# The third part's minimum folded with the other two in one accumulating instruction of VectorE

**Profiler page.** The page is one execution under the profiler, slowest core; times in us unless marked ns, Lnnn a source line. Parts: engine busy times, 40 slices in busy tenths (PEclk is TensorE's granted clock), DMA queues, the critical chain, the costliest instruction groups (busy, mean ns, idle before and its releaser), DMA issues.

```text
span 1232.0 us, 20089 instructions
## 1 busy us (share of the span) xinstructions
PE 1222.2 (99%) x7649; PEld 1127.6 (92%) x7649; DVE 810.5 (66%) x1722; ACT 589.2 (48%) x1228; POOL 663.3 (54%) x547
## 2 busy tenths in 40 slices
PE   8999999999999999999999999999999999999999
PEld 7999999999999899999989989999998998998998
DVE  7999999986877236776476375375375376476444
ACT  7999999844444244444353243243243243243221
POOL 6688888728976485554254254264264254254220
DMA  6777777401111421222221221221221221222112
GB/s 169 114 122 120 128 121 121 96 18 35 53 52 52 137 87 35 85 69 68 57 83 52 68 86 52 69 86 52 69 86 52 69 79 59 69 69 69 52 35 94
DMA packets 98832, 95.26 MB, mean 77 GB/s; under 512 B 14512, under 2 KB 73200, under 8 KB 98736
## 3 DMA queue, kind: packets, MB, share of 16 engines
q1 hardware_dynamic: 98416, 93.63, 30.8%
q10 hardware_dynamic: 320, 0.34, 0.1%
HBM read 88.47 MB, written 2.40 MB: 74 GB/s over the span
## 4 chain that ended last, share of the span: by engine, by line
PE 93%; ACT 5%; issue 1%; DVE 0%; DMA 0%; ACTq 0%
PE bank L1330 15%; PE bank L1332 14%; PE bank L1331 14%; PE bank L1572 11%; PE bank L1573 11%; PE bank L1574 11%; PE bank L1210 5%; PE bank L1183 4%; PE bank L1223 3%; PE bank L1224 3%; ACT probs L1686 2%; ACT pT_hi L1600 2%; PE bank L1296 1%; PE bank L1298 1%; PE bank L1297 1%; ACT k_st L1625 1%
## 5 line engine op out<-in xcount | busy, mean ns | idle before, releaser
L2275 DVE TENSOR_TENSOR c<-bank,c 128x256 f32<-128x256 f32 (+1 forms) x448 | 197.3, 456 | 281.8 <-PE bank L1332 275.3
L1114 POOL TENSOR_TENSOR w_lo<-w_raw,w_hi 128x512 fp32r<-128x512 f32 x128 | 163.7, 1300 | 287.9 <-ACT w_hi L1600 287.9
L1573 PE MATMUL bank<-w_lo,h_hi 128*128 128x512 f32 x578 | 225.2, 390 | 0.0
L1572 PE MATMUL bank<-w_hi,h_hi 128*128 128x512 f32 x578 | 225.1, 390 | 0.0
L1574 PE MATMUL bank<-w_hi,h_lo 128*128 128x512 f32 x578 | 224.4, 388 | 0.0
L1885 ACT ACTIVATE h_hi<-c 128x256 fp32r<-128x256 f32 (+1 forms) x256 | 112.5, 445 | 160.4 <-DVE c L2275 160.1
L1574 PEld LDWEIGHTS bank<-w_hi,h_lo 128*128 128x128 f32 x578 | 108.5, 188 | 22.9
L1600 ACT ACTIVATE c<-bank 128x256 f32<-128x256 f32 (+1 forms) x64 | 26.3, 410 | 214.9 <-PE bank L1332 214.9
L1572 PEld LDWEIGHTS bank<-w_hi,h_hi 128*128 128x128 f32 x578 | 108.6, 188 | 20.8
L1573 PEld LDWEIGHTS bank<-w_lo,h_hi 128*128 128x128 f32 x578 | 108.6, 188 | 20.0
L2038 DVE TENSOR_REDUCE part_min<-bank 128x1 f32<-128x288 f32 (+2 forms) x216 | 108.6, 552 | 21.1 <-PE bank L1224 19.5
(11 more groups left out here) (224 smaller groups left out, 3192.3 us busy)
## 6 DMA issues: line engine op xcount, KB each, us to landing
w_raw<-in_moe_w SPq DMA_DIRECT2D x64, 512.0 KB, 3.6
w_raw<-in_moe_w SPq DMA_DIRECT2D x64, 256.0 KB, 3.1
q_raw<-in_q SPq DMA_DIRECT2D x30, 288.0 KB, 4.8
k_raw<-in_k SPq DMA_DIRECT2D x30, 288.0 KB, 9.1
v_raw<-in_v SPq DMA_DIRECT2D x16, 288.0 KB
wo_raw<-in_moe_w_out SPq DMA_DIRECT2D x12, 384.0 KB, 3.4
gv_raw<-in_moe_w_gate SPq DMA_DIRECT2D x12, 256.0 KB, 3.0
gv_raw<-in_moe_w_val SPq DMA_DIRECT2D x12, 256.0 KB, 3.4
```

Of the source, the lines that this page charges most:

```text
L1114: ins = nc.gpsimd.tensor_tensor(w2_lo[:, u % 2, c], w2_raw[:, c], f32(w2_hi[:, u % 2, c]), ALU.subtract)
L1572: nc.tensor.matmul(dst, hh, wh, start=(first and c == 0), stop=False)
L1573: nc.tensor.matmul(dst, hh, wl, start=False, stop=False)
L2275: nc.vector.tensor_tensor(dst[:, 0:w], bank[:, (u + b) % 3, 0:w], other[:, 0:w], ALU.add).then_inc(done, 1)
```

**Timings so far.**

| What | Before |
|---|---|
| median of three runs | 1233.9 us |
| the profiled execution's own time | 1233.8 us |
| its span | 1232.0 us |
| busy over the span: PE, DVE, ACT, POOL | 99%, 66%, 48%, 54% |
| busy in 120 to 150 us (of 30.00): PE, PEld, DVE, ACT | 29.56, 27.43, 27.54, 27.45 us |
| L2038, minima of the parts, x216 | 552 ns mean, 108.6 us busy |
| granted clock of TensorE in 120 to 150 us | 1.00 |

**Task.**

```python
batch, n_heads, seq, head_dim = (2, 8, 1152, 64)
...
q_pool = q.reshape(B, H, S // factor, factor, D).mean(axis=3)
scores = scale * np.matmul(q_pool, k.transpose(0, 1, 3, 2))
scores = scores - np.max(scores, axis=-1, keepdims=True)
attn = np.exp(scores)
attn = attn / (np.sum(attn, axis=-1, keepdims=True) + 1e-09)
return np.matmul(attn, v).astype(np.float32)
...
gate = 1.0 / (1.0 + np.exp(-(x @ w_gate)))
return (gate * (x @ w_val) @ w_out)            # first block of experts
...
out += P[:, e:e + 1] * (np.maximum(x @ w1[e], 0.0) @ w2[e])   # second block, 8 experts
```

**Change tried.** The first two parts are reduced as before. For the third, a `tensor_scalar` compares each of its 480 elements with the minima of the first two parts (two per-partition scalars from SBUF), writes the 480 results to a new tile `least_of`, which nothing reads, and gives the least of them as its accumulated output into `nmax`. The least of three `part_min` columns is not taken any more. The wait for the minima just written now stands ahead of the instruction over the third part, and the sum for the denominators, in the two tiles of a pair that have it, stands ahead of it too.

```diff
-                ("part_min", [PARTS, QT, NKB], F32),
+                ("part_min", [PARTS, QT, 2], F32),
...
+                ("least_of", [PARTS, SCORE_KEYS[3] - SCORE_KEYS[2]], F32)])
...
-                for j in range(NKB):
+                for j in range(2):
                     dve.wait_ge(s_ready, 3 * g + j + 1)
                     nc.vector.tensor_reduce(part_min[:, t, j:j + 1], scores(j), AX.X, ALU.min).then_inc(min_done, 1)
+                dve.wait_ge(s_ready, 3 * g + 3)
                 if i == COMMON + 1:
                     denominators(2 * pair, 0)
                 if i == 0 and pair >= 1:
                     denominators(2 * pair - 1, 1)
-                dve.wait_ge(min_done, 3 * g + 3)
-                nc.vector.tensor_reduce(nmax[:, t:t + 1], part_min[:, t], AX.X, ALU.min).then_inc(nmax_done, 1)
+                dve.wait_ge(min_done, 2 * g + 2)
+                nc.vector.tensor_scalar(least_of[:], scores(2), part_min[:, t, 0:1], part_min[:, t, 1:2], ALU.min, ALU.min,
+                                        accum_out=nmax[:, t:t + 1]).then_inc(nmax_done, 1)
```

More of the change, by code:

```diff
@@ L180, in build @@
             o_all = allocate(s, [(f"o_all{n}", [PARTS, QLEN], F32) for n in range(ORING)])
-            o_other, r_rows, part_min, nmax, den, rcol, split_scale = allocate(s, [
+            o_other, r_rows, part_min, nmax, den, rcol, split_scale, least_of = allocate(s, [
                 ("o_other", [PARTS, QLEN], F32),
                 ("r_rows", [PARTS, QLEN], F32),
-                ("part_min", [PARTS, QT, NKB], F32),
+                ("part_min", [PARTS, QT, 2], F32),
                 ("nmax", [PARTS, QT], F32),
@@ L187, in build @@
                 ("rcol", [PARTS, 2, QT], F32),
-                ("split_scale", [PARTS, 2], F32)])
+                ("split_scale", [PARTS, 2], F32),
+                ("least_of", [PARTS, SCORE_KEYS[3] - SCORE_KEYS[2]], F32)])
         with ExitStack() as s:
```

**Predicted.** It took TensorE as the attention's bound (busy 29.56 of 30.00 us). Each bias 0.01 us earlier (worth almost nothing) to 0.07 later (0.03 us over 30 to 40 tiles, about 1 us) gave 1234.8 us, range 1232.4 to 1239.0.

**After the run.** Change in run time: +0.76%.

| What | Before | After |
|---|---|---|
| median, all runs beside each other | 1234.58 us (6 runs, 1233.75 to 1238.80) | 1244.49 us (6 runs, 1242.07 to 1246.91) |
| ratio to before, 95% interval | | 1.0076 (1.0064 to 1.0087) |
| the profiled execution's own time, its span | 1233.8, 1232.0 us | 1242.07, 1240.3 us |

The kernel became slower by 0.76%. That is 9.4 us of 1234.6 by the ratio, which is taken over all runs and is not the quotient of the two medians; the medians differ by 9.9 us. The forecast was 1234.8 us with a range up to 1239.0. The expert blocks take what they took (the matmuls of L1573, L1572 and L1574 of before have 225.2, 225.1 and 224.4 us busy, those of after 225.2, 225.1 and 224.4). The time is lost in the attention: from the start of the first tile's first minimum to that of the last tile's it takes 240.5 us before and 248.1 after.

A forecast was written before the change was run, and what follows sets the result against it.

The forecast's parts named there:

- the sum for the new instruction: Attention, end of second minimum to bias: 0.76 us before; after, 0.03 + 0.65 + 0.07 to 0.15 = 0.75 to 0.83 us.
- the change does not remove the last reduction for nothing: VectorE's third part: removing 156 ns and a 0.03 us gap costs the 0.08 us overlap, a gap and probably a read-out.
- the comparison costs what the reduction does, 0.65 us: VectorE's third part: the new comparison over 480 columns was assumed as long as the reduction, 0.65 us.
- the gap ahead of it is 0.03 us: VectorE, ahead of the third instruction: waiting for the second's result, it takes over the 0.03 us gap.
- the read-out adds 0.07 to 0.15 us: VectorE, after the comparison: the accumulated output probably needs its own instruction, as on ScalarE (190 ns, partly overlapped), adding 0.07 to 0.15 us.
- earlier is worth almost nothing: ScalarE's exponential: it follows the bias by 0.03 us and begins while ScalarE's copies still run, making that engine the next limit.
- later passes on "in part": ScalarE to TensorE: full where TensorE already waits, partial elsewhere; 0.03 us over some 30 to 40 of 72 tiles, about 1 us.
- The way named for the other side, slower: Scalar operands or read-out cost 0.1 us extra: nearly all 72 tiles lengthen by 0.07 us and more, about 1239 us; slower, 0.33.

**Why the prediction was wrong.**

The prediction forecast 1234.8 us, no change, with a range of 1232.4 to 1239.0. The kernel took 1244.49 us against 1234.58, 0.76% more (1.0064 to 1.0087). The main cause is that the bias of the exponentials comes 0.14 us later in most tiles, 1.82 us after the start of the first minimum instead of 1.68, and that this bias is a link of the loop that sets a tile's period (exponential, next scores, minima, bias). Dropping the least of three and its gap saves 0.19 us (0.16 + 0.03). Against that the third part's instruction loses its overlap of 0.08 us, stands behind a gap of 0.12 us and is about 0.12 us longer. With 9.4 us lost by the ratio, each 0.01 us of lateness cost about 0.67 us. What failed in the prediction is the sum for the new instruction, in two terms (2 and 3 below), and the price that it put on a late bias (6 and 7).

1. **That the change does not remove the last reduction for nothing: right.** It named three costs (lost overlap, gap, read-out) against the 156 ns and the 0.03 us ahead of them that are saved. All three are in the trace, though the read-out turned out to cost no time. With the wait for the second minimum alone added to the kernel before, the bias came 0.20 us later and the time was 1248.09 us (+0.95%), more than the whole change cost.

2. **That the comparison costs what the reduction does, 0.65 us: wrong, and the larger failed term.** It takes 777 ns. Of that, 60 ns belong to each of the two scalars from SBUF: over the same 480 columns the instruction took 657 ns with two constants, 718 with one scalar and 777 with two, and without accumulation 776. With the third part's minimum of the kernel before taken by the accumulating comparison with two scalars that were ready from the start, and the least of three still taken, the time was 1241.58 us (+0.65%); with constants in their place 1236.67 (+0.09%).

3. **That the gap ahead of it is 0.03 us: wrong.** It was read from the gap ahead of the least of three and is 0.12 us here. The changed code waits first for the scores, which are there already, and then for the second minimum, which blocks. With the same two waits in the other order the gap was 0.04 us, the bias 0.06 us late instead of 0.14, and the changed kernel took 1237.12 us, +0.24% instead of +0.76%. In the kernel before with the wait for the second minimum added, the same turn took the time from 1248.09 to 1241.53 us. The order of two waits was thus worth 0.5% of the changed kernel's time.

4. **That the read-out adds 0.07 to 0.15 us: wrong the other way.** It lasts 83 ns, but ends together with the comparison and adds nothing: over the same columns the comparison took as long with it as the reduction without. The sum from the end of the second minimum reads 0.12 + 0.78 + 0.00 = 0.90 us and not 0.75 to 0.83; before it was 0.76.

5. **That earlier is worth almost nothing: right.** With the least of three left out, and the bias 0.19 us earlier, the time was 1235.04 us against 1235.01 (ratio 0.9988 to 1.0006). The exponential then waits for ScalarE, which takes it up 0.11 us before its copies end, as in the kernel before, and VectorE is idle 25.1 us ahead of its first minima instead of 14.4. So a bias that comes up to 0.19 us earlier gains nothing beyond the interval, and no kernel that ran was faster than the kernel before by more than its interval.

6. **That later passes on "in part", counted as 30 to 40 tiles: too little.** Lateness of 0.12 to 0.20 us cost 8 to 12 us by the ratios, worth 57 to 67 tiles of the 71 that follow another. The slack is below 0.06 us, where a loss of 0.24% was already clear, and the traces let one read it: the exponential starts 0.035 us behind the bias when it waits for the bias alone. In the kernel before, the median is 0.048 us, and only 12 of 72 tiles lie under 0.04; in the changed kernel 60 do. So in the median tile of the kernel before, the bias had only about 0.01 us to spare against ScalarE's copies. The prediction saw that both limits lay close together, but priced only the early side by it.

7. **The way named for the other side, slower: right in kind, too small in size.** It had the two scalar operands or the read-out cost 0.1 us more than allowed, and gave 1239 us from 0.07 us on nearly all 72 tiles. By its own terms 0.1 us more on top of "0.01 us earlier to 0.07 us later" is 0.09 to 0.17 us, and that on 72 tiles is 6.5 to 12 us, about 1240 to 1246: the range left out the rival's own outcome. The scalars cost 0.12 us more than allowed, and the gap, whose growth it did not name, 0.09 more, less the 0.07 to 0.15 that the read-out did not take.

The rival that VectorE simply has more to do falls: 0.12 us of extra small reductions per tile, put behind the bias and not ahead of it, left the time at 1234.89 us (+0.09%, interval from 0 to 0.18%), with the bias as early as before, and in the changed kernel VectorE still stood idle 12.8 us ahead of its first minima at 63 tiles. What stays open is why a satisfied wait ahead of a blocking one costs 0.07 to 0.09 us and one behind it nothing.

**What to carry to other kernels.**

Before two instructions are fused, write down what the second one gave for free: here the last reduction let three independent ones overlap, and the fused form made the third depend on the second, which cost the overlap, a gap, and 60 ns for each scalar it reads. On a loop with little slack, first find out what removing the link entirely would give; here it was nothing, so an earlier bias had nothing to win and a later one much to lose. Where one VectorE instruction stands behind two waits, try the one that will block first and the one that is sure to be satisfied last, and look at the gap in the timeline: it paid in both kernels here, though the reason is not known.

**What the runs showed of the hardware.**

- A VectorE instruction over 128x480 from PSUM took 657 ns as a reduction, as a comparison with constants and as an accumulating comparison alike. Each per-partition scalar from SBUF added 60 ns (718, 777); with two, accumulation made no difference (777, 776). Over 128x288 two scalars made it 576 ns where the reduction took 458.
- The read-out of VectorE's accumulator took 83 ns and lay wholly within the time of the instruction before it; ScalarE's took 190 ns in the kernel before.
- Two waits ahead of one VectorE instruction: satisfied one first, gap of 0.10 us (0.12 ahead of the comparison with scalars that followed two reductions); blocking one first, 0.03 us. Without a wait for the reduction before it, the next one overlapped it by 0.08 us, also when it was the comparison with two scalars.
- The step from "no effect" to "clear effect" is sharp in this kernel: 0.19 us earlier changed nothing, 0.06 us later cost 0.24%.
